# Gated linear attention, routed experts and a feed-forward in one kernel: routing rebuilt, scatters by halves, key stacking before query stacking

**Trace summary.** One profiled execution on the slowest core, in us unless ns is written; L12 is line 12 of the kernel. 1 busy time (PEld: TensorE's weight loads), 2 busy tenths in 40 slices (PEclk: granted clock), 3 DMA queues, 4 the chain that ended last, 5 costly groups with the idle time before them and its releaser, 6 DMA issues.

```text
span 976.7 us, 15187 instructions
## 1 busy us (share of the span) xinstructions
PE 812.3 (83%) x5092; PEld 739.8 (76%) x5092; DVE 626.9 (64%) x1146; ACT 477.6 (49%) x804; POOL 88.4 (9%) x135
## 2 busy tenths in 40 slices
PE   3445402889898992799999499999999999999998
PEld 2233302889797982799999489989999999999897
DVE  5999996799999966777878644443433433433433
ACT  7877754677676726355646233233233333332221
POOL 4000012000000001333434400000000000000000
PEclk9866656899999995699999799999999999999999
DMA  8711114677777778377676400010100200000000
GB/s 248 242 20 18 19 18 103 199 237 253 241 226 236 231 260 306 114 251 265 202 280 227 131 32 1 19 47 1 64 0 0 64 0 0 33 1 1 33 1 33
DMA packets 83378, 113.68 MB, mean 116 GB/s; under 512 B 34400, under 2 KB 57184, under 8 KB 82944
## 3 DMA queue, kind: packets, MB, share of 16 engines
q1 hardware_dynamic: 72960, 92.98, 30.7%
q0 software_dynamic: 3456, 10.62, 3.3%
q10 hardware_dynamic: 6912, 9.44, 2.7%
HBM read 73.56 MB, written 17.69 MB: 93 GB/s over the span
## 4 chain that ended last, share of the span: by engine, by line
PE 60%; DMA 3%; DVE 2%; issue 1%; SPq 0%; ACT 0%; ACTq 0%; DVEq 0%; POOL 0%; POOLq 0%
PE psD L1661 8%; PE psD L1660 8%; PE psD L1662 8%; PE psT L1660 5%; PE psT L1661 5%; PE psT L1662 5%; PE psS L1661 5%; PE psS L1660 5%; PE psS L1662 5%; DMA final<-xs 1%; PE psY L1660 1%; PE psY L1662 1%; PE psY L1661 1%; DMA xl<-final 1%; PE psX L1708 1%
## 5 line engine op out<-in xcount | busy, mean ns | idle before, releaser
L1473 DVE TENSOR_TENSOR r<-rl 128x512 f32<-128x512 f32 x96 | 66.4, 691 | 158.5 <-ACT rl L1057 158.5
L1057 ACT ACTIVATE rl<-psD 128x512 f32<-128x512 f32 x96 | 57.3, 597 | 199.4 <-PE psD L1662 198.4
L1660 PE MATMUL psD<-xlT_hi,wi_hi 128*128 128x512 f32 x288 | 115.3, 400 | 2.5 <-DMA xl<-final 2.5
L1661 PE MATMUL psD<-xlT_lo,wi_hi 128*128 128x512 f32 x288 | 114.3, 397 | 0.0
L1662 PE MATMUL psD<-xlT_hi,wi_lo 128*128 128x512 f32 x288 | 113.3, 393 | 0.0
L1200 DVE TENSOR_TENSOR h_lo<-r,h_hi 128x512 fp32r<-128x512 f32 x96 | 66.4, 692 | 66.0 <-ACT h_hi L1060 66.0
L1060 ACT CAST h_hi<-r 128x512 fp32r<-128x512 f32 x96 | 59.7, 622 | 72.7 <-DVE r L1473 72.7
L1660 PE MATMUL psT<-wo_hi,h_hi 128*128 128x384 f32 x192 | 65.0, 338 | 0.0
L1661 PE MATMUL psS<-wo_lo,h_hi 128*128 128x384 f32 x192 | 65.0, 338 | 0.0
L1660 PE MATMUL psS<-wo_hi,h_hi 128*128 128x384 f32 x192 | 65.0, 338 | 0.0
L1661 PE MATMUL psT<-wo_lo,h_hi 128*128 128x384 f32 x192 | 64.9, 338 | 0.0
(11 more groups left out here) (226 smaller groups left out, 1995.2 us busy)
## 6 DMA issues: line engine op xcount, KB each, us to landing
w1r<-in_moe_w SPq DMA_DIRECT2D x9, 1536.0 KB, 6.4
qk<-in_qkh SPq DMA_DIRECT2D x24, 512.0 KB, 4.1
w2r<-in_moe_w SPq DMA_DIRECT2D x8, 1536.0 KB, 7.9
A<-in_decay SPq DMA_DIRECT2D x16, 576.0 KB, 4.7
Kt<-Ku SPq DMA_DIRECT2D x88, 96.0 KB, 2.9
Qt<-Qu SPq DMA_DIRECT2D x88, 96.0 KB, 2.4
vs<-in_vh SPq DMA_DIRECT2D x24, 256.0 KB, 4.7
rows<-xs ACTq DMA_DIRECT2D x24, 192.0 KB, 4.1
```

The costliest lines, as they stand in the source:

```text
L1057: nc.scalar.activation(rl[:, :], bank[4 + n % 2], ACT.Relu).then_inc(s_rl, 1)
L1473: dve.tensor_tensor(r2[:, n % 2, :], rl[:, :], rl[:, :], ALU.mult).then_inc(s_r2, 1)
L1660: pe.matmul(out, left[0], right[0], start=first, stop=False)
L1661: pe.matmul(out, left[0], right[1], start=False, stop=False)
```

**Starting point.**

| what | value |
|---|---|
| time, median of 3 runs | 976.41 us |
| the profiled execution's own time / its span | 978.49 / 976.7 us |
| busy: TensorE / VectorE / ScalarE / GpSimd | 812.3 / 626.9 / 477.6 / 88.4 us |
| mean granted TensorE clock | 0.91 |
| 200 to 230 us: TensorE / VectorE busy, clock | 26.81 / 28.18 us, 1.00 |
| 350 to 400 us: TensorE / VectorE busy, clock | 28.06 / 31.46 us, 0.67 |
| 550 to 600 us: TensorE / VectorE busy, clock | 40.91 / 25.24 us, 0.85 |
| 600 to 700 us: TensorE / VectorE busy, clock | 100.00 / 38.77 us, 1.00 |

**Reference program.**

```python
def attn(q, k, v, a_re, a_im):                       # B, H, S, D = 4, 8, 768, 48, all float32
    mag = np.sqrt(a_re * a_re + a_im * a_im)
    scale = np.minimum(mag, 0.999) / (mag + 1e-06)
    ar, ai = a_re * scale, a_im * scale
    for t in range(S):                               # S_re, S_im: (B, H, D, D), zero at first
        S_re, S_im = ar_t * S_re - ai_t * S_im + k_t v_t^T, ar_t * S_im + ai_t * S_re
        y[:, :, t] = q_t @ S_re

def moe(x, w_skip, w_gate, w1, w2):                  # x: (3072, 384), 8 experts, w1 384 -> 1024
    do = x @ w_skip > 0                              # the other rows pass through
    logits = x[do] @ w_gate
    e = argmax(logits); gate = softmax(logits)[e]
    out = x.copy()
    out[do] = x[do] + gate * (relu(x[do] @ w1[e]) @ w2[e])

def ffn(x, w_in, w_out):                             # 384 -> 2048 -> 384
    h = np.maximum(x @ w_in, 0.0)
    return h * h @ w_out

y = ffn(moe(rows_of(attn(...))))
```

**Modification.** The second key and query stacking of the first tiles change places with each other, and the last of eight spreadings is issued two transfers at a time in tiles 1 to 6, with its use of the result moved behind it. Routing keeps its arrays by expert, takes the running count from a scan of the one-hot marks, adds it to the ranks in TensorE's accumulation, and builds the token table from marks and their product with a centred token number. GpSimd scatters each half of an expert tile when that half is done, and TensorE finishes one half before the other. The loads of w_out move from SyncE's queue to ScalarE's, the high parts of w_out and most low parts of w_in to later places, and the first feed-forward rows are loaded from two queues. TensorE gets products without a reader (spin) in routing and after the experts.

```diff
-            def spread(b):
+            def spread(b, parts=range(12)):
                 sp.wait_ge(s_pv, 4 * SPREAD * (b + 1))
-                for x in range(2):
+                for n in parts:
+                    x, h, g = n // 6, n // 3 % 2, n % 3
                     t = slice(x * (L + 1) + b * SPREAD + 1, x * (L + 1) + (b + 1) * SPREAD + 1)
-                    for h in range(2):
-                        for g in range(3):
-                            sp.dma_start(A2[HALF * h + 16 * g:HALF * h + 16 * (g + 1), t, :, :],
-                                         A[HALF * h + D:HALF * (h + 1), t, :, g * RC:(g + 1) * RC]).then_inc(s_mv, 16)
+                    sp.dma_start(A2[HALF * h + 16 * g:HALF * h + 16 * (g + 1), t, :, :],
+                                 A[HALF * h + D:HALF * (h + 1), t, :, g * RC:(g + 1) * RC]).then_inc(s_mv, 16)
...
                 spread(b)
+            stack_k(0)
             stack_q(0)
-            stack_k(0)
             load(2)
-            spread(L // SPREAD - 1)
...
-                for n in range(OC):
-                    g = GC // OC
-                    sp.dma_start(wo_raw[:, n * g:(n + 1) * g, :],
-                                 w_out[n * g * P:(n + 1) * g * P, :].rearrange("(j p) d -> p j d", p=P)).then_inc(s_wo[n], 16)
...
+                stack_k(1)
                 stack_q(1)
-                stack_k(1)
...
+                    if 1 <= i <= 6:
+                        spread(L // SPREAD - 1, range(2 * i - 2, 2 * i))
...
-            stage2_stored(sp)
...
             load_w1(0)
+            stage2_stored(sp)
+            sp.wait_ge(s_ntile, 1)
...
-            for n in range(TS):
+            for n in range(TS // 2):
                 sp.dma_start(xl[:, 0, n, :], final_d[n * P:(n + 1) * P, :]).then_inc(s_xf[n], 16)
             sp.sem_inc(s_xl[0], 16)
-            sp.wait_ge(s_xf[TS - 1], 16)
+            for n in range(TS):
+                sp.wait_ge(s_xf[n], 16)
...
-            gp.wait_ge(s_mv, 16 * 12 * (L // SPREAD))
-            ends_of(A2, RC, DC, 8)
 
             def chunks():
-                gp.sem_inc(s_tick, 1)
+                gp.wait_ge(s_mv, 16 * 12 * (L // SPREAD))
+                ends_of(A2, RC, DC, 8)
...
 
             stage2_read(gp)
             io = dict(allow_small_or_imprecise_dtypes=True)
-            gp.iota(desc[:, :, :], pattern=[[0, NT], [-1, E]], base=E, channel_multiplier=0, **io).then_inc(s_rc, 1)
-            gp.memset(ltri[:, :], 1.0).then_inc(s_rk, 1)
+            gp.iota(desc[:, :, :], pattern=[[-1, E], [0, NT]], base=E, channel_multiplier=0, **io).then_inc(s_rc, 1)
+            gp.memset(carry[:, :, :], 1.0).then_inc(s_rk, 1)
             gp.wait_ge(s_rk, 1)
-            gp.affine_select(out=ltri[:, :], in_=ltri[:, :], compare_op=ALU.is_ge, fill=0.0,
...
+            gp.iota(thr[:, :, :], pattern=[[0, E], [SL, N // SL]], base=0, channel_multiplier=0, **io)
             gp.iota(rown[:, :], pattern=[[1, P]], base=0, channel_multiplier=0, **io)
+            gp.iota(tokc[:, :], pattern=[[P, NT]], base=-N // 2, channel_multiplier=1, **io)
...
                 gather(i + 2)
-                gp.wait_ge(s_xo, i * SUB + 2 * SUB)
-                gp.sem_inc(s_tick, 1)
                 for n in range(SUB):
+                    gp.wait_ge(s_xo, i * SUB + SUB + n + 1)
+                    gp.sem_inc(s_tick, 1)
...
                 act.wait_ge(s_p2, i + 1)
+                nc.scalar.activation(root_[:, :], p2[:, :], ACT.Abs_reciprocal_sqrt).then_inc(s_root, 1)
+                act.wait_ge(s_root, i + 1)
                 if i >= 1:
                     act.wait_ge(s_kin, 2 * i)
-                nc.scalar.activation(root_[:, :], p2[:, :], ACT.Abs_reciprocal_sqrt).then_inc(s_root, 1)
...
                 act.copy(wif[0][:, c], wi_rawf[:, c]).then_inc(s_wih, 1)
-            for n in range(OC):
...
             x_part(0)
+            for n in range(OC):
+                g = GC // OC
+                act.dma_start(wo_raw[:, n * g:(n + 1) * g, :],
...
 
+            for n in range(OC):
+                wo_high(n)
             stage4_done(act, tiles)
+            act.wait_ge(s_sc_out, tiles * (16 * SUB))
+            act.sem_inc(s_ticka, 1)
+            for n in range(TS // 2, TS):
+                act.dma_start(xl[:, 0, n, :], final_d[n * P:(n + 1) * P, :]).then_inc(s_xf[n], 16)
...
             dve.tensor_scalar(flag[:, :], least[0:1, 1:2], LEAST, None, ALU.is_ge).then_inc(s_flag, 1)
             error(0)
+            summed(1)
             invert(0)
             divided(0)
             keys(0)
             queries(0)
-            summed(1)
             error(1)
+            summed(2)
             invert(1)
             divided(1)
             keys(1)
             queries(1)
-            summed(2)
 
             def low(out, whole, high, done):
...
-            then(dve.tensor_tensor(oh[:, :, :], desc[:, :, :], bc(mark[:, :], 2, E), ALU.is_equal))
+            then(dve.tensor_tensor(by_expert(oh), desc[:, :, :], bc(mark[:, :], 1, E), ALU.is_equal))
+            dve.wait_ge(s_rk, 2)
+            then(dve.tensor_tensor_scan(line(inc), carry[:, :, :].rearrange("p e t -> p (e t)"), line(oh), 0.0,
+                                        ALU.mult, ALU.add))
+            then(dve.memset(one_e[:, :], 1.0))
...
-            then(dve.tensor_copy(gate_hi[:, :], gate[:, :]))
-            then(dve.tensor_tensor(gate_lo[:, :], gate[:, :], gate_hi[:, :].bitcast(F32), ALU.subtract))
-            dve.wait_ge(s_rk, 3)
-
-            tot_ps = bank[4][:, NT * E:2 * NT * E].rearrange("p (e t) -> p e t", e=E)
-            rank_ps = bank[4][:, 0:NT * E].rearrange("p (t e) -> p t e", e=E)
+            dve.wait_ge(s_rk, 4)
             dve.wait_ge(s_rank, 1)
-            cum = ex[:, :, :].rearrange("p t e -> p (t e)").rearrange("p (e t) -> p e t", e=E)
-            then(dve.tensor_tensor_scan(cum.rearrange("p e t -> p (e t)"), carry[:, :, :].rearrange("p e t -> p (e t)"),
-                                        bank[4][:, NT * E:2 * NT * E], 0.0, ALU.mult, ALU.add))
-            then(dve.tensor_tensor(cnt[:, :, :], bc(cum[:, :, NT - 1], 2, N // SL), thr[:, :, :], ALU.is_gt))
+            then(dve.tensor_tensor(cnt[:, :, :], bc(bank[6][:, 0:E], 2, N // SL), thr[:, :, :], ALU.is_gt))
             then(dve.tensor_reduce(cnt_e[:, :], cnt[:, :, :], AX.X, ALU.add))
-            then(dve.memset(one_e[:, :], 1.0))
             then(dve.tensor_tensor_scan(cum_e[:, :], one_e[:, :], cnt_e[:, :], 0.0, ALU.mult, ALU.add))
             then(dve.tensor_tensor(cmpj[:, :, :], tj[:, :, :], bc(cum_e[:, :], 1, TT), ALU.is_ge))
             then(dve.tensor_reduce(eidf[:, :], cmpj[:, :, :], AX.X, ALU.add))
-            then(dve.tensor_scalar(eid[:, :], eidf[:, :], float(E - 1), None, ALU.min))
-            then(dve.tensor_scalar(ntile[:, :], cum_e[:, E - 1:E], 1.0, None, ALU.max))
-            dve.sem_inc(s_eid, 1)
-            dve.sem_inc(s_ntile, 1)
+            dve.tensor_scalar(eid[:, :], eidf[:, :], float(E - 1), None, ALU.min).then_inc(s_eid, 1)
             then(dve.tensor_tensor(base_e[:, :], cum_e[:, :], cnt_e[:, :], ALU.subtract))
-            then(dve.tensor_tensor(cum, cum, tot_ps, ALU.subtract))
-            then(dve.tensor_tensor(acc[:, :, :], rank_ps, cum.rearrange("p e t -> p t e"), ALU.add))
-            then(dve.scalar_tensor_tensor(out=acc[:, :, :], in0=bc(base_e[:, :], 1, NT), scalar=float(SL),
-                                          in1=acc[:, :, :], op0=ALU.mult, op1=ALU.add))
-            then(dve.tensor_tensor(acc[:, :, :], acc[:, :, :], oh[:, :, :], ALU.mult))
-            then(dve.tensor_reduce(slot[:, :], acc[:, :, :], AX.X, ALU.add))
+            dve.tensor_scalar(ntile[:, :], cum_e[:, E - 1:E], 1.0, None, ALU.max).then_inc(s_ntile, 1)
+            dve.wait_ge(s_rank, 2)
+            then(dve.scalar_tensor_tensor(out=by_expert(acc), in0=bc(base_e[:, :], 2, NT), scalar=float(SL),
+                                          in1=bank[4][:, 0:NT * E].rearrange("p (e t) -> p e t", e=E),
+                                          op0=ALU.mult, op1=ALU.add))
+            then(dve.tensor_tensor(line(acc), line(acc), line(oh), ALU.mult))
+            then(dve.tensor_reduce(slot[:, :], by_token(acc), AX.X, ALU.add))
 
             then(dve.tensor_scalar(pos_i[:, :], slot[:, :], -1.0, None, ALU.add))
-            then(dve.tensor_scalar(pos_b[:, :], pos_i[:, :], 7, None, ALU.arith_shift_right))
+            dve.tensor_scalar(pos_b[:, :], pos_i[:, :], 7, None, ALU.arith_shift_right)
             then(dve.tensor_scalar(pos_a[:, :], pos_i[:, :], P - 1, None, ALU.bitwise_and))
-            then(dve.tensor_scalar(pos_s[:, :], pos_i[:, :], SL - 1, None, ALU.bitwise_and))
-            then(dve.tensor_scalar(rest[:, :], pos_b[:, :], 0.0, None, ALU.add))
-            then(dve.tensor_scalar(slot[:, :], pos_a[:, :], 0.0, None, ALU.add))
-            then(dve.tensor_tensor(total[:, :], lane[:, :], pos_s[:, :], ALU.subtract))
```

(153 more changed lines are left out.)

12 lines of the change are left out of this document (3 added, 9 removed).

**After the run.** Run time went down by 1.5%.

The changed kernel takes 963.61 us (median of 4 runs, 959.16 to 965.6) against 976.75 us for the kernel before in runs on the same chip: a ratio of 0.9853, 95% interval 0.9812 to 0.9893, or 13 to 14 us less. The profiled execution has a span of 962.2 us against 976.7.

A forecast was written before the change was run, and what follows sets the result against it. Before the experts the prediction saw a chain of waits, not a saturated engine, with full TensorE stretches unchanged. Savings of 7 + 6 + 3.6 + 1 = 17.6 us gave about 959 us, range 949 to 968.

The forecast's parts named there:

- four terms: Whole kernel: savings of 7 us in attention, 6 in routing, 3.6 from experts to feed-forward and 1 for the clock.
- Attention, 7 us forecast: Start of attention tiles: second tile's keys at about 162 us; 8 us gained, less about 1 for transfers meeting extra ones.
- VectorE then runs at about 95% for the rest of the stage, so the 8 us stay: Attention tiles after the third: VectorE nearly full, so the earlier start (165.5 instead of 173.51 us) carries through.
- Routing, 6 us forecast: Routing up to the first expert product: 5 us from VectorE's shorter chain plus x parts freed from a wait, 6 in all.
- the 5 forecast: VectorE before the table product: about ten small operations and one of three wide ones go, 5 us.
- the sixth microsecond: First expert product: x parts no longer wait behind a 1.75 us split of w_in, making 6 us in all.
- ScalarE's exponential in routing: Routing: the exponential still waits for stores behind w_in's load, so nothing is gained there.
- Experts to feed-forward, 3.6 us forecast: Gap after experts: scatter issue 1.3, row loads from two queues 0.9, second block's load 1.4; 3.6 of 15 us.
- row loads from two queues: Gap from experts to feed-forward: issuing the row loads from two queues saves 0.9 us.
- Clock, 1 us forecast: Idle products may keep the clock up; slow first products cost about 2.8 and 1.5 us, of which 1 is counted.
- The danger that I named: ScalarE held 10.85 us by w_out's loads, experts' weights some 8 late, spreading 1 per tile: about 984 us; slower: chance 0.03.

**Why the prediction was right.**

The time forecast was 959 us, 949 to 968; it is 963.6. Of the 17.6 us forecast as saved, 13.1 came between the medians and 14.5 between the two profiled spans. The forecast added four terms, all of the right kind: in the profiled pair three brought 1.0 to 2.7 us less than forecast and one 1.4 us more, so part of the closeness is luck. Routing (4.63 us) and the attention tiles (4.35 us) are the main causes there, about equal.

**Attention, 7 us forecast.** The cause is that the last spreading (twelve transfers from A to A2) no longer stands in SyncE's queue ahead of the second tile's keys. In the profiles the stage, from the decays' end (the end of the first stage) to the logits' sum, takes 211.0, 213.6, 214.8 and 217.6 us in four kernels with the changed start (mean 214.3), and 220.5, 221.1 and 221.9 us in three with the spreading ahead of the tiles (mean 221.2): 6.9 us between the means. The two groups do not overlap, but executions of the same attention code differ by up to 6.6 us, so the size is uncertain by some us. Giving the keys precedence but leaving the spreading in one piece left the stage at 221.1 us, so without moving the spreading nothing is gained. In the profiled execution itself only 4.35 us remain. The step that failed there is "VectorE then runs at about 95% for the rest of the stage, so the 8 us stay": the third tile's keys came 8.0 us earlier as forecast, but from the third tile's product with the mask to the last one's VectorE stood idle for 15.8 of 176.8 us, against 10.1 of 170.5 before (9.6 to 12.4 of 170 to 173 in the three others with the same attention code, where more of the 8 us stayed). It ran into waits for the tiles' own key and query transfers (2.9 us lost at tile 6, the first after a tile without a state update, and less at tiles 7, 11, 12 and 18). My next guess, that the spreading's transfers among the tiles cause the loss, was wrong: with those left out it was the same at tile 6 (mask product 71.4 us after the decays' end, 71.1 with them). Why one execution of the same attention code loses 3 us more than another stays open.

**Routing, 6 us forecast.** Here it was 4.6 us in the profiled pair. The main part is VectorE's chain of small operations: from the sum from which the gates are made to the product that makes the token table 12.72 us became 7.98, and 7.98 to 8.00 in every kernel with the short chain, so 4.7 us for the 5 forecast. With operations of that kind put back this stretch took 11.76 us, and routing 3.1 to 3.7 us more than in three kernels whose first row gather was as quick (5.8 to 6.0 us from the token table to the row turns, TensorE's transposes of the gathered rows). What failed is the sixth microsecond, from x parts (the low parts of the gathered rows) that no longer wait behind a split of w_in. I had given that split as 1.75 us; it took 2.28, and the x parts waited for 1.4 us of it. They no longer do, but the change also copies the table of gates after them, and TensorE, which used to read the number of tiles earlier, reads it after that copy: the first product comes 1.4 us after the x parts where it came 0.1 us after. That is read from the timeline and the code and was not tried by itself; it is 1.4 to 1.5 us in all seven kernels with that order. The mean over the kernels with the short chain, 30.7 us against 37.0, is nearer the forecast; their row gathers took 5.8 to 7.8 us.

The forecast also said that ScalarE's exponential in routing would still wait for the row stores behind w_in's load, so that nothing is gained there. That held: the store of the third last tile landed 11.24 us after its issue (11.45 before), though w_out's load was gone. The Trainium skill's page "DMA: Bandwidth & Descriptors", section "Queues, rings and completion order", says that each DMA engine goes round the queues in turn, a packet at a time, and drains one packet's descriptors before it switches. The trace agrees in so far as a store of 192 KB on ScalarE's queue took twice the 5.1 us of its median between 165 and 260 us, while w_in's three loads of 1 MB stood on SyncE's.

**Experts to feed-forward, 3.6 us forecast.** It was 2.6. The forecast counted 1.3 us for a scatter issue off the chain, 1.4 for the second block's load and 0.9 for row loads from two queues. The scatter's issue left the chain: from the last half's evacuation to its issue 2.76 us became 1.47, and 2.76 again with both scatters behind both halves. The wait for the second block's load is gone: from the rows' last low part to the first product 1.4 us became 0.2, in all seven kernels. The mis-sized term is the row loads from two queues: the fourth load was issued 0.74 us after the scatter's landing instead of 1.70, about as forecast, but the slowest load then took 5.5 us to land where it had been 3.6. From the scatter's landing to the end of the last row turns 7.1 us went by, where it had been 7.5. In two other kernels with the same loads none took more than 3.4 us, and that stretch was 5.4 and 6.3 us; why the loads are late in some executions stays open. (I had also given 15 us for the time between the scatter's row and the first product's; those two rows are 12.6 us apart, and the 15 are counted from the last evacuation.)

**Clock, 1 us forecast.** It was 2.4: 1.4 in the feed-forward and 1.05 in the first expert tile. The first belongs to the idle products after the experts: without them the granted clock was 0.63 instead of 1.00 in the feed-forward's first 4.2 us, and its first block took 69.8 us, as before, instead of 67.9 to 68.4. The second lies in when the clock rises. It rose 3.4 us after the first expert product, where it had been 5.8, and products of 256 columns start 0.21 us apart until then (1.2 GHz) and 0.12 after (2.4 GHz). Over all kernels with the change it rose after 2.9 to 4.7 us, and the first tile took 10.0 to 10.8 us, longer where it rose later. It does not come from the idle products in routing: without them the clock rose after 3.5 us and the tile took 10.28. What makes it rise earlier than before stays open.

So the change is faster because three stretches of waiting got shorter: the start of the attention tiles (4.35 us in the profiled pair, 6.9 over all profiles), routing (4.63, of which VectorE's chain 4.7 less small losses) and the way to the feed-forward (2.6); the clock gave 2.4 more. The danger that I named, ScalarE held by w_out's loads as SyncE was (10.85 us behind w_in's loads), did not come in the changed kernel, where the four issues took 2.40 us. In four kernels with the same loads they took 4.7 to 5.1 us, and ScalarE's first work on an expert's product came 0.7 to 1.1 us later; their first tiles, 10.0 to 10.8 us, were not longer than the others' for it.

**What to carry to other kernels.**

In a queue that issues in order, look at what stands ahead of the first transfer that an engine waits for, and move work that is needed only much later behind it; giving the urgent transfer precedence once is not enough if a long batch follows it. A chain of small dependent operations between two full stages passes most of its length to the end (3.1 to 3.7 of 3.8 us here), and by the timeline work moved out of such a chain gains nothing where another step is moved in behind it. When the runs of a kernel spread as widely as the effect, cut profiles at the same events and compare stretches over several kernels that share the code: one pair of profiles gave 4.35 us for a stretch where seven gave 6.9.

**What the runs showed of the hardware that was not expected.**

Identical attention code took 211.0 to 217.6 us in four executions, with the loss at waits for transfers between tiles in the changed kernel's profile; such a spread can hide or mimic effects of 3 us in a whole kernel.

The feed-forward, TensorE full at granted clock 1.00, took 410.55 and 410.60 us in two executions and 413.28 to 413.45 in four. The two are the kernels with both scatters together and with routing's chain lengthened; nothing in the feed-forward's own code differs. The 2.8 us are spread evenly: each of the blocks behind the first took 67.90 us there and 68.33 in the others. Why is open.

After the idle stretch before the feed-forward, products of 512 columns started 0.43 us apart in the kernel before at the lower level of the clock (1.2 GHz) and 0.23 us apart at the higher (2.4 GHz). The Trainium skill's page "TensorE: Matmul & The Clock Gate", section "Wait — 56ns, not 53.3ns?", gives 426.7 and 215.7 ns from start to start for back-to-back products of that width; the first agrees, the second is shorter than the 0.23 us measured here.
